# Attention output: values as weights on TensorE's column halves, rows turned back in a block's last step

**Trace summary.** How to read it: one execution, slowest core, us unless ns; L and a number is a source line. 1 busy time by engine, 2 the same in 40 slices (tenths; PEclk the granted TensorE clock), 3 DMA queues, 4 the chain that set the end, 5 groups by cost and what they waited for, 6 DMA issues and landing times. The chain is left out here.

```text
span 1076.8 us, 23711 instructions
## 1 busy us (share of the span) xinstructions
PE 991.0 (92%) x5772; PEld 820.2 (76%) x5773; DVE 498.6 (46%) x1749; ACT 473.1 (44%) x1140; POOL 236.5 (22%) x313
## 2 busy tenths in 40 slices
PE   6998999997489999999999999949999999999996
PEld 3887878777378888888888888737888888888884
DVE  3767777777636633546363663554111132111132
ACT  4666666666334532535354543505222243222342
POOL 3222222223531111221111131121111221111121
PEclk7999999999689999999999999979999999999998
DMA  5323333335156321235151551027311124111110
GB/s 147 90 91 110 93 106 105 93 112 184 50 209 235 123 101 40 95 133 196 40 185 36 190 189 38 23 91 279 125 48 40 40 99 144 40 49 40 40 40 2
DMA packets 67011, 110.10 MB, mean 102 GB/s; under 512 B 31020, under 2 KB 31900, under 8 KB 66976
## 3 DMA queue, kind: packets, MB, share of 16 engines
q1 hardware_dynamic: 57952, 86.66, 24.9%
q0 software_dynamic: 8880, 22.43, 5.7%
q10 hardware_dynamic: 144, 0.60, 0.2%
HBM read 86.08 MB, written 25.46 MB: 104 GB/s over the span
## 5 line engine op out<-in xcount | busy, mean ns | idle before, releaser
L906 PE MATMUL h_ps<-slots,xhi 128*128 (+1 forms) x440 | 180.8, 411 | 5.2 <-DVE xlo L1058 4.8
L906 PE MATMUL y_ps<-slots,hThi 128*128 x440 | 181.6, 413 | 3.9 <-DVE hTlo L1114 3.9
L908 PE MATMUL y_ps<-slots,hTlo 128*128 x440 | 174.4, 396 | 0.0
L907 PE MATMUL y_ps<-slots,hThi 128*128 x440 | 174.4, 396 | 0.0
L907 PE MATMUL h_ps<-slots,xhi 128*128 (+1 forms) x440 | 173.6, 395 | 0.0
L908 PE MATMUL h_ps<-slots,xlo 128*128 (+1 forms) x440 | 173.4, 394 | 0.0
L1114 DVE TENSOR_TENSOR hTlo<-hT_ps,hThi 128x512 fp32r<-128x512 f32 x110 | 70.9, 686 | 182.1 <-ACT hThi L1037 181.8
L1058 DVE TENSOR_TENSOR xlo<-x_ps,xhi 128x512 fp32r<-128x512 f32 x57 | 39.4, 691 | 239.4 <-ACT xhi L1012 238.5
L1006 ACT ACTIVATE hid<-h_ps 128x512 f32<-128x512 f32 x110 | 65.9, 599 | 191.3 <-PE h_ps L908 191.3
L1032 ACT ACTIVATE yrow<-y_ps,paybuf 128x512 f32<-128x512 f32 x55 | 37.9, 688 | 217.8 <-PE y_ps L908 217.8
L355 PE MATMUL attn_out<-values,probsT 128*128 128x128 f32 x704 | 106.2, 293 | 26.1 <-DVE xrow L572 20.4
(11 more groups left out here) (177 smaller groups left out, 1438.6 us busy)
## 6 DMA issues: line engine op xcount, KB each, us to landing
staging<-in_w SPq DMA_DIRECT2D x48, 1024.0 KB, 6.2
xin<-bucket SPq DMA_DIRECT2D x57, 256.0 KB, 2.7
raw<-in_qk SPq DMA_DIRECT2D x24, 520.0 KB, 3.5
values<-in_v SPq DMA_DIRECT2D x24, 256.0 KB, 4.0
bucket<-zeros POOLq DMA_DIRECT2D x10, 264.0 KB, 2.4
bucket<-zeros SPq DMA_DIRECT2D x6, 264.0 KB, 2.2
paybuf<-bucket POOLq DMA_DIRECT2D x55, 8.0 KB, 2.1
consts<-in_consts ACTq DMA_DIRECT2D x1, 584.0 KB, 6.1
```

Of the source, the lines that this page charges most:

```text
L906: pe.matmul(out, lhs_hi[:, c, :], hi, start=(start and k == 0), stop=False, skip_group_check=True)
L907: pe.matmul(out, lhs_hi[:, c, :], lo, start=False, stop=False, skip_group_check=True)
L908: mm = pe.matmul(out, lhs_lo[:, c, :], hi, start=False, stop=(stop and k == len(chunks) - 1), skip_group_check=True)
```

**Old kernel.**

- time, median of 3 runs: 1078.9 us
- the profiled execution: 1078.93 us, span 1076.8 us
- PE busy in the span: 991.0 us (92%)
- VectorE (DVE) busy: 498.6 us (46%)
- ScalarE (ACT) busy: 473.1 us (44%)

**Task.**

```python
# attention: B=4 sequences, H=8 heads, S=768 positions, 64 elements a head; 4 sink keys, window 128
scores = q @ k.T / 8
keep   = key < 4 or 0 <= query - key < 128
a      = softmax(where(keep, scores, -1e9))
x      = (a @ v), heads side by side            # 3072 rows x 512

# two expert layers, one after the other; 8 experts of 512 -> 1024 -> 512
logits = x @ w_gate (second layer: + modality_bias[modality_id])
e      = argmax(logits);  g = softmax(logits)[e]
x      = g * (relu(x @ w1[e]) @ w2[e])
```

**Change tried.** In `weigh` the operands change places: the values of one head (128 keys by 64) are the weights, on the column half hh of the array, and the turned probabilities are the 128 moving columns. The output is the transposed attention output, two heads to a 128x128 square. Two pairs are weighed together, in every other step, one step later than their copies are there. The sink product becomes four matmuls, with the sinks' values of the sequence as weights, copied by GpSimd once a sequence. ScalarE copies the sum out of PSUM undivided (`oT`), and in the block's last step TensorE turns it back (`turn_rows`), VectorE divides it into rows, and `gate` forms logits of each head apart, which VectorE divides and sums (`divide_logits`, `choose`). The values are loaded without room for zeros, and the zeros in `values` and `gate_wide` are no longer set.

```diff
@@ -123,20 +123,23 @@
     q_lo = sb("q_lo", [P, 2, PAIRS, P], F32R)
     k_hi = sb("k_hi", [P, PAIRS, 2, BAND], F32R)
     k_lo = sb("k_lo", [P, PAIRS, 2, BAND], F32R)
-    values = sb("values", [P, NBLK, 2 * H, DH], F32)
+    values = sb("values", [P, NBLK, D], F32)
     vsink = sb("vsink", [3 * H * NSINK, B, D], F32R)
+    vsink_now = sb("vsink_now", [3 * H * NSINK, D], F32R)
     probs = sb("probs", [P, 2, H, KEYS], F32)
     psink = sb("psink", [P, 3, H, NSINK], F32)
     sums = sb("sums", [P, 2, H], F32)
     denom = sb("denom", [P, H], F32)
     rsum = sb("rsum", [P, H], F32)
     nmax = sb("nmax", [P, 2, 2], F32)
-    probsT = sb("probsT", [P, 2, 2, 2, P], F32)
+    probsT = sb("probsT", [P, PAIRS, 2, 2, P], F32)
     sinkT = sb("sinkT", [3 * H * NSINK, P], F32R)
     xrow = sb("xrow", [P, 2, ROW], F32)
-    xT = sb("xT", [P, DC, P], F32)
+    oT = sb("oT", [P, PAIRS, P], F32)
     masks = cst("masks").rearrange("p (a n) -> p a n", a=4)
-    gate_wide = sb("gate_wide", [P, DC, GATE_COLS], F32)
+    gate_wide = sb("gate_wide", [P, PAIRS, GATE_COLS], F32)
+    head_logits = sb("head_logits", [P, H, E], F32)
+    head_parts = sb("head_parts", [P, H, E], F32)
     modal = sb("modal", [P, TILES * 2], I32)
     modalf = sb("modalf", [P, TILES], F32)
     ismod = sb("ismod", [P, 2, TILES], F32)
...
@@ -240,9 +243,9 @@
     def pair_copy(copy, j):
 
         i, k, g = of(j)
-        bank = t_ps[(5 * g + [0, 1, 3, 4][k]) % 2][:, :].rearrange("p (h c n) -> p h c n", h=2, c=2)
+        bank = t_ps[(5 * g + [0, 1, 2, 4][k]) % 2][:, :].rearrange("p (h c n) -> p h c n", h=2, c=2)
         lo = 1 if i == 0 else 0
-        return copy(probsT[:, j % 2, :, lo:, :], bank[:, :, lo:, :])
+        return copy(probsT[:, k, :, lo:, :], bank[:, :, lo:, :])
 
     def first_piece(s, b):
 
...
@@ -260,15 +263,14 @@
             if has(b, 4 * (i - NBLK)):
 
                 sp.wait_ge(out_ready, b * NBLK + (min(i + 2, NBLK) - NBLK))
-            sp.dma_start(values[:, i, 0::2, :],
-                         dram["v"][bass.ds(b, 1), i].rearrange("a p (h n) -> p (a h) n", h=H))\
+            sp.dma_start(values[:, i, :], dram["v"][bass.ds(b, 1), i].rearrange("a p n -> p (a n)"))\
               .then_inc(values_loaded[i], 16)
 
         load(0, 0)
         load(1, 0)
...
@@ -318,14 +320,14 @@
         def turn(j, b):
             i, k, g = of(j)
             pe.wait_ge(probs_ready, b * STEPS + (j + 1))
-            bank = t_ps[(5 * g + [0, 1, 3, 4][k]) % 2]
-            if k == 3:
-                if has(b, 4 * g - 1):
-                    pe.wait_ge(xT_ready, b * NBLK + g)
-            elif k == 2:
-                pair_out(4 * g + 1, b)
-            elif has(b, 4 * g - 2 + k):
-                pair_out(4 * g - 2 + k, b)
+            bank = t_ps[(5 * g + [0, 1, 2, 4][k]) % 2]
+            if k == 0:
+                if has(b, 4 * (g - 2)):
+                    pe.wait_ge(x_ready, b * NBLK + (g - 1))
+            elif k >= 2:
+                pair_out(4 * g + 2 * (k - 2), b)
+            elif has(b, 4 * g - 1):
+                pair_out(4 * g - 1, b)
             for hh in range(2):
                 for c in range(1 if i == 0 else 0, 2):
@@ -341,46 +343,47 @@
                   .then_inc(sink_turned, 1)
 
         def weigh(j, b):
-            i, k, g = of(j)
+            i, k0, g = of(j)
             pair_out(j, b)
-            if k == 0:
+            pair_out(j + 1, b)
+            if k0 == 0:
                 pe.wait_ge(values_loaded[i], (b + g // NBLK) * 16 + 16)
-            if k == 0 and has(b, 4 * g - 1):
-                pe.wait_ge(x_ready, b * NBLK + g)
-            if isinstance(b, int) and b == 0 and j == 0:
-                pe.wait_ge(pads_zero, 1)
-            for hh in range(2):
-                h = 2 * k + hh
-                for c in range(1 if i == 0 else 0, 2):
-                    mm = pe.matmul(o_ps[:, k * 2 * DH:(k + 1) * 2 * DH], probsT[:, j % 2, hh, c, :],
-                                   values[:, key_block(i, c), 2 * h - hh:2 * h - hh + 2, :].rearrange("p a n -> p (a n)"),
-                                   start=(h == 0 and c == (1 if i == 0 else 0)), stop=False,
-                                   skip_group_check=True)
+            if k0 == 0 and has(b, 4 * g - 1):
+                pe.wait_ge(oT_ready, b * NBLK + g)
+            first = 1 if i == 0 else 0
+            for k in (k0, k0 + 1):
+                for c in range(first, 2):
+                    for hh in range(2):
+                        h = 2 * k + hh
+                        mm = pe.matmul(o_ps[hh * DH:(hh + 1) * DH, k * P:(k + 1) * P],
+                                       values[:, key_block(i, c), h * DH:(h + 1) * DH], probsT[:, k, hh, c, :],
+                                       start=(k == 0 and c == first), stop=False, skip_group_check=True)
             mm.then_inc(pv_done, 1)
-            if k == PAIRS - 1:
-                if isinstance(b, int) and b == 0:
-                    pe.wait_ge(vsink_split, 1)
+            if k0 == 2:
+                if i == 0:
+                    pe.wait_ge(vsink_placed, b + g // NBLK + 1)
                 pe.wait_ge(sink_ready, b * NBLK + (g + 1))
-                bb = b + g // NBLK
-                pe.matmul(o_ps[:, :], sinkT[:, :], vsink[:, bass.ds(bb, 1), :].rearrange("p a n -> p (a n)"),
-                          start=False, stop=True, skip_group_check=True).then_inc(out_ready, 1)
-
-        def turn_x(g, b):
-            pe.wait_ge(x_ready, b * NBLK + (g + 1))
-            bank = t_ps[(5 * (g + 1) + 2) % 2]
-            if has(b, 4 * g + 4):
-                pair_out(4 * g + 4, b)
-            for c in range(DC):
-                mm = pe.transpose(bank[:, c * P:(c + 1) * P], xrow[:, g % 2, c * P:(c + 1) * P], ident)
-            mm.then_inc(x_turned, 1)
+                for k in range(PAIRS):
+                    mm = pe.matmul(o_ps[:, k * P:(k + 1) * P], vsink_now[:, k * P:(k + 1) * P], sinkT[:, :],
+                                   start=False, stop=(k == PAIRS - 1), skip_group_check=True)
+                mm.then_inc(out_ready, 1)
+
+        def turn_rows(g, b):
+            pe.wait_ge(oT_ready, b * NBLK + (g + 1))
+            bank = t_ps[(5 * (g + 1) + 3) % 2]
+            if has(b, 4 * g + 5):
+                pair_out(4 * g + 5, b)
+            for k in range(PAIRS):
+                mm = pe.transpose(bank[:, k * P:(k + 1) * P], oT[:, k, :], ident)
+            mm.then_inc(rows_turned, 1)
 
         def gate(g, b):
-            pe.wait_ge(xT_ready, b * NBLK + (g + 1))
+            pe.wait_ge(oT_ready, b * NBLK + (g + 1))
             if has(b, 4 * g - 1):
                 pe.wait_ge(pos_ready, b * NBLK + g)
-            for c in range(DC):
-                mm = pe.matmul(logits_wide, xT[:, c, :], gate_wide[:, c, :],
-                               start=(c == 0), stop=(c == DC - 1), skip_group_check=True)
+            for k in range(PAIRS):
+                mm = pe.matmul(logits_wide, oT[:, k, :], gate_wide[:, k, :],
+                               start=(k == 0), stop=(k == PAIRS - 1), skip_group_check=True)
             mm.then_inc(logits_ready, 1)
 
         def rank(g, b):
@@ -405,13 +408,12 @@
         def step(s, b):
             if has(b, s):
                 scores(s, b)
-            if has(b, s - 2):
-                weigh(s - 2, b)
+            if s % 2 == 0 and has(b, s - 3):
+                weigh(s - 4, b)
             if has(b, s - 1):
                 turn(s - 1, b)
-            if s % 4 == 2 and has(b, s - 3):
-                turn_x((s - 3) // 4, b)
             if s % 4 == 3 and has(b, s - 4):
+                turn_rows((s - 4) // 4, b)
                 gate((s - 4) // 4, b)
             if s % 4 == 1 and has(b, s - 6):
                 rank((s - 6) // 4, b)
@@ -447,8 +449,8 @@
             i, k, g = of(j)
             if k % 2 == 0:
                 act.wait_ge(turned, b * STEPS + (j + 1))
-                if has(b, j - 2):
-                    act.wait_ge(pv_done, b * STEPS + (j - 1))
+                if has(b, j - 4):
+                    act.wait_ge(pv_done, b * QSTEPS + (j // 2 - 1))
                 pair_copy(nc.scalar.copy, j).then_inc(pT_act, 1)
             if k == PAIRS - 1:
                 act.wait_ge(sink_turned, b * NBLK + (g + 1))
@@ -461,6 +463,12 @@
                 out_T(s - 1, b)
             if has(b, s):
                 exps(s, b)
+            if s % 4 == 2 and has(b, s - 3):
+                g = (s - 3) // 4
+                act.wait_ge(out_ready, b * NBLK + (g + 1))
+                if has(b, 4 * g - 1):
+                    act.wait_ge(logits_ready, b * NBLK + g)
+                nc.scalar.copy(oT[:, :, :].rearrange("p k n -> p (k n)"), o_ps[:, :]).then_inc(oT_ready, 1)
             if s % 4 == 1 and has(b, s + 3):
                 round_q((s + 3) // 4, b)
             if s % 2 == 1 and has(b, s + 3):
@@ -470,19 +478,12 @@
                 for rows in (low, mid):
                     last = nc.scalar.copy(vsink[rows, :, :], vsink_raw)
```

(72 more changed lines are left out.)

**Predicted.** The prediction bounded an attention block by TensorE and VectorE, 8.3 us each, neither reached: 9.4 us instead of about 10.6. The 1.2 us saved, times 24 blocks, is 29 us, giving 1050 us, range 1036 to 1070 us.

**Effect.** New time over old: 1.0236, so slower.

The changed kernel took 1103.49 us (median of four runs, 1099.05 to 1108.24) where the kernel before took 1078.43 us. The ratio is 1.0236, with a 95% interval of 1.0181 to 1.0291: slower by about 25 us, clear of noise; whether by more than 2% the interval leaves open. One of the four runs of the kernel before took 1978.38 us and is left out of the ratio. The profiled execution of the changed kernel is one of 1108.24 us with a span of 1106.7 us.

A forecast was written before the change was run, and what follows sets the result against it.

The forecast's parts named there:

- That the weighing halves: Attention blocks: weighing by the values falls from 4.0 to about 2.1 us a block if column halves run at once.
- That the wait for xrow goes: Weighing in attention: its wait for xrow, 0.8 us a block, goes because ScalarE's copy frees the accumulator earlier.
- That TensorE would need some 8.3 us a block, and VectorE 8.3 us: Attention block: work of each engine after the change, VectorE's being 7.9 us plus two small operations near 0.22 us.
- the 0.4 us that the forecast added back: TensorE in an attention block: cost of the sink product as four matmuls and of switches of the array's shape.
- That the block would fall to 9.4 us from these two: Attention block: from about 10.6 to 9.4 us, 1.2 us less, with neither engine's 8.3 us reached.
- the 1.1 us that it allowed for engines waiting in series: Attention block: time above the 8.3 us bounds, for VectorE waiting in the last step on copy, turn and normalise.
- The way to the other side that the forecast named: Attention weighing: halves do not overlap, 4.0 us stay, about 1072 us; chance of within 2% was 0.29.
- the forecast gain: Attention stage: 1.2 us less in each of 24 blocks, 29 us in all.

**Why the prediction was wrong.**

The forecast was 1050 us, faster by 2.7%; the kernel took 1103.49 us. The main cause of the measured outcome, a kernel slower than before, is TensorE's granted clock in the attention blocks: between 60 and 240 us it fell from a mean of 1.00 to 0.85. The change took work out of TensorE's odd steps, TensorE stood idle there, and behind these gaps it ran at 1.2 GHz for microseconds at a time. What shows it: with 16 matmuls of zeros put in front of the rank matmuls in each block (the two that count the rows of each expert, once VectorE has chosen), and nothing else done otherwise than the wait for the sinks' turned probabilities taken earlier, the clock was 1.00 and the time 1080.82 us. That is 22.7 us less for more work, nearly the whole of the loss. Of the 53.5 us between forecast and measurement this is the smaller part: 30.8 us are missing at full clock too.

The Trainium skill, "TensorE: Matmul & The Clock Gate", Part 1, says that the throttled state is the default one and that activity releases it. The run with filler agrees: TensorE busy for 157.47 of 180 us at 1.00, against 152.07 us at 0.85.

- **That the weighing halves**, from 4.0 to about 2.1 us a block, because the two column halves run at once, was right in size and in reason: 16 passes take 1.02 us at full clock, so 2.0 us a block. The records show two passes starting 5 to 8 ns apart and such a pair every 109 to 110 ns, where before one pass started every 111 to 112 ns. The Trainium skill, "TensorEngine Tiling (Array Packing)", Key Properties, says that different tiles of the array can load weights and multiply in parallel; the trace agrees, by these pairs. A second way to the same number, that weights of 64 columns load faster, gives next to nothing here: a load took 136 ns at full clock, against 192 ns for the 128 columns of the gate's matmuls, yet the pairs follow each other no more than 3 ns sooner than the single passes did. The Trainium skill, "TensorE: Matmul & The Clock Gate", section "LDWEIGHTS (loading the stationary operand)", has the time of a load go with the columns; by these two durations half the columns take less, but not half. With two matmuls in a row on the same half the 16 passes took 1.07 us, and most of them still started in pairs.
- **That the wait for xrow goes** was right: 13.2 us in 180 us before, none after.
- **That TensorE would need some 8.3 us a block, and VectorE 8.3 us**, was right. With filler and full clock TensorE's own work is 157.47 less 16.9 us of filler, over 17 blocks: 8.3 us. VectorE's is 139.65 us over 17: 8.2 us. No row showed the 0.4 us that the forecast added back for the sinks' four matmuls and for switches of the array's shape; with it the forecast had TensorE's work 1.5 us a block lower, and it fell by 1.4 us. What a switch costs no run shows.
- **That the block would fall to 9.4 us from these two** is the step that failed, and for two reasons. It had no term for the clock (22.7 us), though the kernel before already lost clock where TensorE had less to do: 1.00 from 60 to 240 us, with 164.31 of 180 us busy, and 0.82 from 240 to 300 us, in which the stage ends, with 38.26 of 60 us busy. And the 1.1 us that it allowed for engines waiting in series was too small even at full clock: with the filler the block took 10.6 us, as before the change, where 8.3 and 1.1 had made 9.4. The 23.7 us that TensorE saved in 180 us (164.31 us of work before, 140.6 after) are there again as filler (16.9 us) and waits: 21.3 us for the probabilities, which were none before, against the 13.2 us for xrow that went.
- **The wait that the forecast did not look for** is the one ahead of the rank, 13.0 us in 15 blocks. Before, each step had a weighing of about 1 us, which ran while VectorE and ScalarE made the next probabilities and while VectorE chose the expert. With two pairs weighed in every even step, the odd ones have none; and the choice itself has two more operations ahead of it, 225 and 223 ns. Its place in VectorE's queue has a part in it too: in one block after the change the gate's logits lay ready from 159.71 us, and VectorE came to them at 162.70 us, behind the copy of the turned probabilities. Before the change it stood behind that copy as well (in one block the logits were ready at 162.99 us and taken up at 165.45 us), and no run moved it. A later choice does the same to the kernel before: with four small operations of 1.04 us put ahead of it, and no column halves, the clock fell to 0.91 and the time rose to 1127.54 us.
- **The way to the other side that the forecast named**, that the halves do not overlap and 1072 us remain, was the wrong one.

Where the forecast gain went at full clock is shown only in part. Neither the rank's wait nor the clock holds it: with the rank behind the next weighing and filler in the step it left, there was no wait for the choice, the clock was 1.00, and the kernel took 1080.39 us. The waits then form a ring of TensorE's scores, VectorE's maximum, ScalarE's exp and TensorE's turn. That this ring sets 10.6 us is read from the waits and argued; no run shortened one of its links. Nor was full clock tried without filler, which itself takes 0.7 us or more of TensorE's time a block and, in the run just told, a wait of its own (7.6 us in 16 blocks), so a part of the gain may hide behind it.

**What to carry to other kernels.**

Before taking work from an engine that is nine tenths busy, ask what that work was covering: here one weighing in each step covered the time that the two other engines took for the next one, and taking it out of every other step laid the wait bare. On TensorE a new gap cost more than its length here, so read the granted clock by stretch, not only the busy share, and cost the change at both levels. A filler that computes nothing is a cheap experiment: it made this kernel 22.7 us faster, and so told the lost clock from the waits.

**What the runs showed of the hardware.**

- A gap that is short beside the low stretch behind it: TensorE was busy for 1.43 of 3 us, and the granted clock was then 0.50 for six microseconds of unbroken work.
- The sum of idle time does not decide the clock: with the rank matmuls behind the next weighing TensorE was idle for 33.6 of 180 us at a clock of 0.93, with the change as it was for 27.9 us at 0.85. With the change as it was, the two gaps of an odd step lie next to each other.
- An operation off the main work can cost twice its length: 1.04 us of VectorE's time ahead of the choice lengthened each block of the kernel before by 2.0 us.
- Two column halves ran at once for fp32: with weights of 128x64 and 128 moving columns two passes started 5 to 8 ns apart and a pair every 109 to 110 ns, against one pass every 111 to 112 ns with weights of 128x128. Over a whole group that is 64 ns a pass, the first pair's longer start included, against 125 ns. With two matmuls in a row on the same half it was 67 ns.
